# Common tile's scores in three passes, and the third part's minimum taken together with the other two

**Profile.** How to read it: one execution, slowest core, us unless ns; L and a number is a source line. 1 busy time by engine, 2 the same in 40 slices (tenths; PEclk the granted TensorE clock), 3 DMA queues, 4 the chain that set the end, 5 groups by cost and what they waited for, 6 DMA issues and landing times.

```text
span 1232.0 us, 20089 instructions
## 1 busy us (share of the span) xinstructions
PE 1222.2 (99%) x7649; PEld 1127.6 (92%) x7649; DVE 810.5 (66%) x1722; ACT 589.2 (48%) x1228; POOL 663.3 (54%) x547
## 2 busy tenths in 40 slices
PE   8999999999999999999999999999999999999999
PEld 7999999999999899999989989999998998998998
DVE  7999999986877236776476375375375376476444
ACT  7999999844444244444353243243243243243221
POOL 6688888728976485554254254264264254254220
DMA  6777777401111421222221221221221221222112
GB/s 169 114 122 120 128 121 121 96 18 35 53 52 52 137 87 35 85 69 68 57 83 52 68 86 52 69 86 52 69 86 52 69 79 59 69 69 69 52 35 94
DMA packets 98832, 95.26 MB, mean 77 GB/s; under 512 B 14512, under 2 KB 73200, under 8 KB 98736
## 3 DMA queue, kind: packets, MB, share of 16 engines
q1 hardware_dynamic: 98416, 93.63, 30.8%
q10 hardware_dynamic: 320, 0.34, 0.1%
HBM read 88.47 MB, written 2.40 MB: 74 GB/s over the span
## 4 chain that ended last, share of the span: by engine, by line
PE 93%; ACT 5%; issue 1%; DVE 0%; DMA 0%; ACTq 0%
PE bank L1330 15%; PE bank L1332 14%; PE bank L1331 14%; PE bank L1572 11%; PE bank L1573 11%; PE bank L1574 11%; PE bank L1210 5%; PE bank L1183 4%; PE bank L1223 3%; PE bank L1224 3%; ACT probs L1686 2%; ACT pT_hi L1600 2%; PE bank L1296 1%; PE bank L1298 1%; PE bank L1297 1%; ACT k_st L1625 1%
## 5 line engine op out<-in xcount | busy, mean ns | idle before, releaser
L2275 DVE TENSOR_TENSOR c<-bank,c 128x256 f32<-128x256 f32 (+1 forms) x448 | 197.3, 456 | 281.8 <-PE bank L1332 275.3
L1114 POOL TENSOR_TENSOR w_lo<-w_raw,w_hi 128x512 fp32r<-128x512 f32 x128 | 163.7, 1300 | 287.9 <-ACT w_hi L1600 287.9
L1573 PE MATMUL bank<-w_lo,h_hi 128*128 128x512 f32 x578 | 225.2, 390 | 0.0
L1572 PE MATMUL bank<-w_hi,h_hi 128*128 128x512 f32 x578 | 225.1, 390 | 0.0
L1574 PE MATMUL bank<-w_hi,h_lo 128*128 128x512 f32 x578 | 224.4, 388 | 0.0
L1885 ACT ACTIVATE h_hi<-c 128x256 fp32r<-128x256 f32 (+1 forms) x256 | 112.5, 445 | 160.4 <-DVE c L2275 160.1
L1574 PEld LDWEIGHTS bank<-w_hi,h_lo 128*128 128x128 f32 x578 | 108.5, 188 | 22.9
L1600 ACT ACTIVATE c<-bank 128x256 f32<-128x256 f32 (+1 forms) x64 | 26.3, 410 | 214.9 <-PE bank L1332 214.9
L1572 PEld LDWEIGHTS bank<-w_hi,h_hi 128*128 128x128 f32 x578 | 108.6, 188 | 20.8
L1573 PEld LDWEIGHTS bank<-w_lo,h_hi 128*128 128x128 f32 x578 | 108.6, 188 | 20.0
L2038 DVE TENSOR_REDUCE part_min<-bank 128x1 f32<-128x288 f32 (+2 forms) x216 | 108.6, 552 | 21.1 <-PE bank L1224 19.5
(11 more groups left out here) (224 smaller groups left out, 3192.3 us busy)
## 6 DMA issues: line engine op xcount, KB each, us to landing
w_raw<-in_moe_w SPq DMA_DIRECT2D x64, 512.0 KB, 3.6
w_raw<-in_moe_w SPq DMA_DIRECT2D x64, 256.0 KB, 3.1
q_raw<-in_q SPq DMA_DIRECT2D x30, 288.0 KB, 4.8
k_raw<-in_k SPq DMA_DIRECT2D x30, 288.0 KB, 9.1
v_raw<-in_v SPq DMA_DIRECT2D x16, 288.0 KB
wo_raw<-in_moe_w_out SPq DMA_DIRECT2D x12, 384.0 KB, 3.4
gv_raw<-in_moe_w_gate SPq DMA_DIRECT2D x12, 256.0 KB, 3.0
gv_raw<-in_moe_w_val SPq DMA_DIRECT2D x12, 256.0 KB, 3.4
```

The costliest lines, as they stand in the source:

```text
L1114: ins = nc.gpsimd.tensor_tensor(w2_lo[:, u % 2, c], w2_raw[:, c], f32(w2_hi[:, u % 2, c]), ALU.subtract)
L1572: nc.tensor.matmul(dst, hh, wh, start=(first and c == 0), stop=False)
L1573: nc.tensor.matmul(dst, hh, wl, start=False, stop=False)
L2275: nc.vector.tensor_tensor(dst[:, 0:w], bank[:, (u + b) % 3, 0:w], other[:, 0:w], ALU.add).then_inc(done, 1)
```

**Timings so far.**

| | before |
|---|---|
| median of three runs | 1233.9 us |
| the profiled execution's own time | 1233.8 us |
| its span | 1232.0 us |
| TensorE matmul (PE) busy | 1222.2 us, 99% |
| TensorE weight load (PEld) busy | 1127.6 us, 92% |
| VectorE (DVE) busy | 810.5 us, 66% |
| ScalarE (ACT) busy | 589.2 us, 48% |
| GpSimd (POOL) busy | 663.3 us, 54% |
| chain that ended last | PE 93%, ACT 5%, issue 1% |

**Task.**

```python
q_pool = q.reshape(B, H, S // factor, factor, D).mean(axis=3)
scores = scale * np.matmul(q_pool, k.transpose(0, 1, 3, 2))
scores = scores - np.max(scores, axis=-1, keepdims=True)
attn = np.exp(scores)
attn = attn / (np.sum(attn, axis=-1, keepdims=True) + 1e-09)
attn_out = np.matmul(attn, v)
...
gate = 1.0 / (1.0 + np.exp(-(x @ w_gate)))
val = x @ w_val
x = gate * val @ w_out
...
for e in range(E):
    h = np.maximum(x @ w1[e], 0.0)
    ye = h @ w2[e]
    out += P[:, e:e + 1] * ye
```

**Modification.** Two things are altered together. First, odd heads now hold the low keys on partitions 64 to 127 and the high ones on 0 to 63, with `q_hi` and its scales turned round in the same way. `q_lo` becomes one buffer whose columns 512 to 639 hold the even head's low queries on the upper half and the odd head's on the lower half. Two transfers per pair copy the high keys of both heads into `k_both`, and the common tile is made of two passes with `q_hi` and one of `q_lo` with `k_both`. In the first pair no copy is made: it keeps four passes, the second over `k_both`'s first 128 columns, where the even head's low queries are put, and the fourth over 64 partitions. Second, the minimum of the third part and the small reduction over the three parts' minima become one `tensor_scalar` with the two other minima as scalar operands and an accumulated output, which writes its elements to `least_of`.

```diff
@@ -171,21 +171,23 @@
                 ("k_st0", [PARTS, SEQ], F32R),
                 ("k_st2", [PARTS, SEQ], F32R)])
             q_hi = pair("q_hi", [PARTS, QT * PARTS], F32R)
-            q_lo = pair("q_lo", [PARTS, QT * PARTS], F32R)
+            q_lo, = allocate(s, [("q_lo", [PARTS, 2 * QLEN], F32R)])
...
+            o_other, r_rows, part_min, nmax, den, rcol, split_scale, k_both, least_of = allocate(s, [
                 ("o_other", [PARTS, QLEN], F32),
                 ("r_rows", [PARTS, QLEN], F32),
-                ("part_min", [PARTS, QT, NKB], F32),
+                ("part_min", [PARTS, QT, 2], F32),
                 ("nmax", [PARTS, QT], F32),
                 ("den", [PARTS, 2, QT], F32),
                 ("rcol", [PARTS, 2, QT], F32),
-                ("split_scale", [PARTS, 2], F32)])
+                ("split_scale", [PARTS, 4], F32),
+                ("k_both", [PARTS, SEQ], F32R),
+                ("least_of", [PARTS, SCORE_KEYS[3] - SCORE_KEYS[2]], F32)])
 
         with ExitStack() as s:
 
...
@@ -498,12 +500,21 @@
             k0, k1 = (KPIECES if h >= 2 else FIRST_KPIECES)[piece]
             return k_st[h % KRING][:, k0:k1], k_raw[h % 2][:, k0:k1]
 
+        def k_scale(h):
+            return split_scale[:, 2 * (h % 2):2 * (h % 2) + 1]
+
+        def q_scale(h):
+            return split_scale[:, 2 * (h % 2) + 1:2 * (h % 2) + 2]
+
+        def q_lo_of(a, rows):
+            return q_lo[rows_of(rows), a * QLEN:(a + 1) * QLEN]
+
         def q_cols(a):
             return slice(DIM * a, DIM * a + QLEN)
 
 
         def q_there(h):
-            return q_lo_done[h > 0], h if h else len(FIRST_QPIECES)
+            return q_lo_done[h > 0], h if h else len(FIRST_QPIECES) + 1
 
 
 
@@ -745,6 +756,14 @@
                 sp.wait_ge(r_stored[a], 16 * (h // 2) + 16)
                 sp.dma_start(r_rows[rows_of(a), :], r_dram[a, DIM * a:DIM * a + QLEN].partition_broadcast(DIM)).then_inc(r_loaded[a], 16)
 
+            def load_both(p):
+                h = 2 * p
+                sp.wait_ge(k_hi_done, 2 * (h + 1))
+                sp.wait_ge(s_ready, 3 * (PAIR * (p - 1) + COMMON + 1))
+                for a in range(2):
+                    rows = rows_of(1 - a)
+                    sp.dma_start(f32(k_both[rows]), f32(k_st[(h + a) % KRING][rows])).then_inc(both_loaded, 16)
+
             def pair_of_heads(p):
                 h = 2 * p
                 if h < LAST:
@@ -754,6 +773,7 @@
                     load_gv(0, 0)
                     sp.dma_start(router_raw[:], router_dram).then_inc(router_loaded, 16)
                 if p >= 1:
+                    load_both(p)
                     store_recip(h - 2, 0)
                 if h < LAST:
                     load_kq(h + 3)
@@ -874,9 +894,10 @@
                                     pattern=[[-1, PARTS]], channel_multiplier=1).then_inc(const_done, 1)
             nc.gpsimd.memset(ones[:], 1.0).then_inc(const_done, 1)
             for a, pad in enumerate((slice(QLEN, QT * PARTS), slice(0, DIM))):
-                nc.gpsimd.memset(f32(q_lo[a][:]), 0.0).then_inc(const_done, 1)
+                nc.gpsimd.memset(f32(q_lo[:, a * QLEN:(a + 1) * QLEN]), 0.0).then_inc(const_done, 1)
                 nc.gpsimd.memset(f32(q_hi[a][:, pad]), 0.0).then_inc(const_done, 1)
-            pool.wait_ge(const_done, 6)
+            nc.gpsimd.memset(f32(k_both[:, 0:PARTS]), 0.0).then_inc(const_done, 1)
+            pool.wait_ge(const_done, 7)
 
             def sum_q(h):
                 a = h % 2
@@ -888,9 +909,9 @@
 
             def q_lo_part(h):
                 a = h % 2
-                at = (rows_of(1), q_cols(a))
+                rows = 1 - a
                 pool.wait_ge(*((q_hi_done, h + 1) if h < 2 else (q_hi_late_done, h - 1)))
-                nc.gpsimd.tensor_tensor(q_lo[a][at], q_sum[a][rows_of(1)], f32(q_hi[a][at]),
+                nc.gpsimd.tensor_tensor(q_lo_of(a, rows), q_sum[a][rows_of(rows)], f32(q_hi[a][rows_of(rows), q_cols(a)]),
                                         ALU.subtract).then_inc(q_lo_done[1], 1)
                 pool.wait_ge(*q_there(h))
 
...
@@ -919,8 +940,8 @@
                 if piece == 2:
                     st, raw = k_of(1, 2)
                     pool.wait_ge(k_loaded[1], k_loads(1))
-                    pool.wait_ge(scale_set, 4)
-                    nc.gpsimd.tensor_tensor(st, raw, split_scale[:, 0:1].to_broadcast([PARTS, st.shape[1]]),
+                    pool.wait_ge(scale_set, 5)
+                    nc.gpsimd.tensor_tensor(st, raw, k_scale(1).to_broadcast([PARTS, st.shape[1]]),
                                             ALU.mult).then_inc(k_second_hi_done, 1)
                     pool.wait_ge(k_second_hi_done, 1)
                 else:
@@ -981,6 +1002,7 @@
             def pair_of_heads(p):
                 h = 2 * p
                 if p >= 1:
+                    pool.wait_ge(*((v_split, h) if p == 1 else (x_done, p - 1)))
                     split_k(h + 1)
                     pool.wait_ge(*k_there(h + 1, 2))
                     q_hi_late(h + 1)
@@ -992,6 +1014,7 @@
                     q_lo_part(1)
                     split_second_k(0)
                     split_second_k(1)
+                    pool.wait_ge(*k_there(1, 2))
                 split_v(h, 0)
                 if h < LAST:
                     sum_q(h + 2)
@@ -1215,13 +1238,27 @@
 
 
             def score(pair, i, j):
-                heads = (0, 1) if i == COMMON else (int(i > COMMON),)
-                for a in heads:
+                keys = slice(SCORE_KEYS[j], SCORE_KEYS[j + 1])
+                low = slice(i * PARTS, (i + 1) * PARTS)
+
+                def high(a, start):
                     t = i - COMMON * a
-                    qs = slice(t * PARTS, (t + 1) * PARTS)
-                    ks = k_st[(2 * pair + a) % KRING][:, SCORE_KEYS[j]:SCORE_KEYS[j + 1]]
-                    nc.tensor.matmul(scores(j), q_hi[a][:, qs], ks, start=(a == heads[0]), stop=False)
-                    mm = nc.tensor.matmul(scores(j), q_lo[a][:, qs], ks, start=False, stop=(a == heads[-1]))
+                    ks = k_st[(2 * pair + a) % KRING][:, keys]
+                    nc.tensor.matmul(scores(j), q_hi[a][:, t * PARTS:(t + 1) * PARTS], ks, start=start, stop=False)
+                    return ks
+
+                if i != COMMON:
+                    ks = high(int(i > COMMON), True)
+                    mm = nc.tensor.matmul(scores(j), q_lo[:, low], ks, start=False, stop=True)
+                elif pair == 0:
+                    ks = high(0, True)
+                    nc.tensor.matmul(scores(j), k_both[:, 0:PARTS], ks, start=False, stop=False)
+                    ks = high(1, False)
+                    mm = nc.tensor.matmul(scores(j), q_lo[rows_of(0), low], ks[rows_of(0)], start=False, stop=True)
+                else:
+                    for a in range(2):
+                        high(a, a == 0)
+                    mm = nc.tensor.matmul(scores(j), q_lo[:, low], k_both[:, keys], start=False, stop=True)
                 mm.then_inc(s_ready, 1)
 
 
@@ -1234,6 +1271,8 @@
                     else:
                         pe.wait_ge(*q_there(h))
                         pe.wait_ge(*k_there(h, 1))
+                if i == COMMON and pair >= 1:
+                    pe.wait_ge(both_loaded, 32 * pair)
                 if g == 1:
                     pe.wait_ge(q_lo_done[0], 2)
                 if g == 2:
...
@@ -1983,7 +2022,13 @@
                     dve.wait_ge(q_begin_hi_done, piece + 1)
                 else:
                     dve.wait_ge(q_hi_done, 1)
-                lo_part(q_lo[0][at], q_sum[0][at], q_hi[0][at], q_lo_done[0])
+                lo_part(q_lo[at], q_sum[0][at], q_hi[0][at], q_lo_done[0])
+
+            def first_common_lo():
+                dve.wait_ge(const_done, 7)
+                dve.wait_ge(q_hi_done, 1)
+                at = (rows_of(1), slice(COMMON * PARTS, QLEN))
+                lo_part(k_both[rows_of(1), 0:DIM], q_sum[0][at], q_hi[0][at], q_lo_done[0])
 
             def split_first_k(piece):
                 st, raw = k_of(0, piece)
@@ -2033,17 +2078,21 @@
             def tile(g, pair, i):
                 h = 2 * pair + (i >= COMMON)
                 t = i % QT
-                for j in range(NKB):
+                for j in range(2):
                     dve.wait_ge(s_ready, 3 * g + j + 1)
                     nc.vector.tensor_reduce(part_min[:, t, j:j + 1], scores(j), AX.X, ALU.min).then_inc(min_done, 1)
+                dve.wait_ge(s_ready, 3 * g + 3)
                 if i == COMMON + 1:
                     denominators(2 * pair, 0)
                 if i == 0 and pair >= 1:
                     denominators(2 * pair - 1, 1)
-                dve.wait_ge(min_done, 3 * g + 3)
-                nc.vector.tensor_reduce(nmax[:, t:t + 1], part_min[:, t], AX.X, ALU.min).then_inc(nmax_done, 1)
+                dve.wait_ge(min_done, 2 * g + 2)
```

(28 more changed lines are left out.)

**After the run.** Change in run time: +0.40%.

The changed kernel takes 1239.36 us (median of 11 runs, 1238.24 to 1245.82) against 1234.64 us for the kernel before (11 runs): a ratio of 1.0040, 95% interval 1.0029 to 1.0051. It is slower by about 5 us; 1229.7 us was forecast.

A forecast was written before the change was run, and what follows sets the result against it. TensorE was taken to bound the kernel, and mostly the attention stage too. 3.2 us from the passes plus 1.0 us from the minimum made 4.2 us off 1233.9, so 1229.7 us, range 1226.3 to 1232.8.

The forecast's parts named there:

- The minimum: Third part's minimum on VectorE: dropping the 0.16 us reduction, less a likely read, gains 0.03 us per tile, 1.0 us.
- Only the 34 tiles of 72 count: Attention loop: the minimum's gain was counted only in 34 tiles where the exponential ended TensorE's idle time, 11.9 us.
- The rival that the forecast gave: VectorE's minimum: accumulating form costs 0.2 us more in 34 tiles, 6.8 us lost against 3.2 gained, 1237.5 us; slower 0.07.
- The common tile saves 0.52 us in seven pairs: Common tile's score passes on TensorE: one of four dropped saves 0.52 us in 7 of 8 pairs, 3.6 us, taken as 3.2.
- The first pair keeps four passes, at no cost: First pair's common tile: keeps its four score passes, so gains nothing; no loss was counted there.
- The copy is off the path: Copy of high keys: two transfers a pair, issued about five tiles ahead, off the path; no cost counted.

**Why the prediction was wrong.**

The main cause of the slowdown is the new minimum. Its accumulating operation on the third part needs the minima of the other two as operands, so it waits until they are written, where the old reduction of the third part ran on without waiting. With the new minimum alone the kernel took 1242.16 us, 7.8 us more than before; with its operands made constants and the wait dropped it took 1234.94 us, as before (1235.56 us on that chip); and the old kernel with only that wait added took 1246.51 us against 1234.51.

- **The minimum: VectorE loses a small reduction, a read of the result eats most of the gain, and 0.03 us is won in each of 34 tiles.** This step failed in sign and size. The forecast named the wait for the two minima and gave it no price. It costs 0.20 us from the first reduction to the third operation (1.04 against 0.84 us); the operation with its read is about 0.06 us shorter than the two reductions it replaces; most tiles grow from 3.23 to 3.37 us. That the scalars come from memory makes the operation 121 ns longer; without the wait this cost nothing measurable (1234.94 against 1235.22 us with immediate constants), and with the wait it was not tried. The read itself was guessed well as a separate instruction, and is cheap: 84 ns, against 176 to 192 ns on ScalarE.
- **Only the 34 tiles of 72 count in which TensorE waited for the exponential.** Also wrong. In the kernel before, the loop from exponential to scores to minimum to exponential and TensorE's own work were balanced at 3.23 us: a loop 0.06 us shorter (constants, no wait) left the tile at 3.23 us, and one 0.20 us longer (the wait alone) made it 3.42 us. So an absent idle wait did not mean slack. In pairs 3 to 8 the scores of the second to fourth tile followed TensorE's pass before them without a gap, and with the new minimum these tiles still grew by 0.12 to 0.14 us. All steps together give 0.85 us per pair, 6.8 us of the 7.8 measured. The rival that the forecast gave, 0.2 us in 34 tiles and 1237.5 us, came closest to the time. It had the sign right, but the tiles were too few, and it put the 0.2 us down to a dearer accumulating form, where the runs show the wait.
- **The common tile saves 0.52 us in seven pairs, 3.6 us, of which 3.2 reach the end.** The price of the pass was right: without copies, common tiles fell from 4.37 to 3.85 us in seven pairs. But the first part alone gave only 1.5 us (1232.86 against 1234.35 us), because of two terms that the forecast set to zero.
- **The first pair keeps four passes, at no cost.** In each of the three parts of keys its fourth pass runs over 64 partitions instead of 128, and its common tile took 5.48 us instead of 4.37. With that pass at full height it took 4.37 us again. The 1.1 us is shown in the traces; the medians without and with the full-height pass (1232.86 and 1233.36 us, on different chips) are too close together to show it.
- **The copy is off the path.** Issued in the middle of the loads for the next heads, it took up to 15.6 us to land, and TensorE waited 3.4 us in two pairs of the profiled execution. Leaving the copies out gave 1.3 us in the median. With the even head's half issued earlier, no pass waited for a copy, and the median fell by 2.8 us (1233.36 to 1230.53 us).

The sum: 3.6 us gained by the passes, 1.1 lost in the first pair, 1 to 3 lost to the copies, 7 to 8 lost to the minimum, which makes 5 to 8 us lost; measured were 4.7 us in the median and 7.9 us between the two profiled executions. The parts are within the intervals of adding up: the ratio of the first part alone (0.9988) times that of the minimum alone (1.0062) is 1.0050, and 1.0040 (1.0029 to 1.0051) was measured for both. With the old minimum, the full-height pass and the earlier copy the first part took 1230.53 us against 1235.56 (ratio 0.9960), faster than both kernels. That it lies near the 1229.7 us forecast for the whole is luck: the forecast counted on 3.2 us from this part and on a gain from the minimum.

**What to carry to other kernels.**

Before fusing a small reduction into the last of several independent operations, ask which of them it makes dependent: a wait on the engine's own previous result cost 0.2 us here, more than the 0.16 us operation that it removed. If the wait can't be avoided, independent work of the same engine in front of it may fill it: where the reduction of the denominators (0.16 us) stood there, the tile grew by 0.06 us instead of 0.14. No run moved other work there. In a loop through several engines, add up the loop itself (exponential, scores, minimum) and compare it with the busiest engine's work per turn; where both were equal here, 0.20 us more in the loop made a turn 0.19 us longer, also in tiles in which TensorE had shown no wait. A transfer that has five tiles of time must be judged by the slowest landing in the burst in which it is issued, and its issue moved to a quiet stretch if it can be.

**What the runs showed of the hardware.**

- A wait on VectorE for its own two reductions from PSUM costs about 0.2 us: three reductions took 1.49 us in a row and 1.68 us with one wait between the second and the third. Without a wait an operation starts some 0.08 us before the profiled end of the one before. The Trainium skill, in "VectorE: DVE Perf Modes", section "The DRAIN you can't avoid", says that a semaphore after each of a chain of copies costs nothing extra. The trace here does not agree, for reductions from PSUM: with a wait for the result the kernel lost 12.0 us.
- With a small reduction of VectorE's own in between, the operation that waits started 0.96 us after the first reduction, and 1.04 us without it; the tile grew by 0.06 us instead of 0.14.
- Passes over 64 partitions between passes over 128 are dear: in a tile with three of them, 5.48 us instead of 4.37, or 0.37 us per half-height pass. The Trainium skill, in "TensorEngine Tiling (Array Packing)", section "Key Properties", says that changing the tiling mode drains the TensorE. The trace agrees in that a change of height costs time: the pass after a half-height one over 384 keys started 0.37 us later than it, instead of 0.17 us. It does not show the drain itself.
- `tensor_scalar` with an accumulated output runs as two instructions, 650 ns over 480 columns with immediate scalars, 771 to 777 ns with scalars read from memory, and 84 ns for the read.
